# A linear-attention and feed-forward kernel on one core: two state buffers, warm-up products in the waits of the first jobs, the split of x a slot later, jobs 8 to 11 in the blocks of 512 tokens

### What is the reference?

```python
# attention: B, H, S, D = 4, 8, 768, 48; alpha between 0.8 and 1
for t in range(S):
    state = alpha[:, :, t, :, None] * state + np.einsum('bhd,bhe->bhde', k[:, :, t], v[:, :, t])
    y[:, :, t] = np.einsum('bhd,bhde->bhe', q[:, :, t], state)
x = y.transpose(0, 2, 1, 3).reshape(B * S, H * D)          # 3072 tokens x 384
# layer 1: d_model 384, d_ff 2048
h = x @ w_in;  g = np.maximum(0.01 * h, h);  x = g @ w_out
# layer 2, same sizes, its own weights
h = x @ w_in;  g = np.where(h > 0, h, np.exp(np.minimum(h, 0)) - 1);  out = g @ w_out
```

### Which lines change?

`state_in` gets two buffers, by the job's parity, so that `carry_state(d)` waits for the result of job d - 2 and no longer of job d - 1. TensorE's warm-up products (on `restart`, into a bank that is free) are put at three more places ahead of the first slot: 2, 3 and 1. The first products of slots 0 and 1 go tile of x by tile of x. ScalarE copies both halves of job 1's result (VectorE took one); it casts weights 4 and 5 after the high parts of slots 0 and 1. Layer 1's `split_x` comes three slots after its job's attend (two before), bounded by the block's end, and behind the low parts of the weights within a slot. `chain_decays` goes with the second `invert`. Jobs 8 to 11 move from slots 27, 31, 35 and 39 to 30, 33, 36 and 39, and job 8 becomes one of the jobs whose states are updated two slots later. Slots 0 to 31 are those of the blocks of 256 tokens.

```diff
-EARLY_SLOTS = (3, 8, 12, 16, 20, 24)
+EARLY_SLOTS = (3, 8, 12, 16, 20, 24, 30, 33, 36, 39)
+LONE_JOBS = 9
...
-    CASTS_BEFORE = 6
+    CASTS_BEFORE = 4 + LAG
...
-        near = d >= 1 + len(EARLY_SLOTS) and d + 1 in JOB_SLOT
+        near = d >= LONE_JOBS - 1 and d + 1 in JOB_SLOT
         ATTEND_AT[JOB_SLOT[d + 1] if near else slot + 3] = d
...
-    LONE_JOBS = FIRST_JOBS + len(EARLY_SLOTS)
...
-                    slot = ATTEND_SLOT[2 * (first + i) + (1 if k else 0)] + 2
+                    slot = min(ATTEND_SLOT[2 * (first + i) + (1 if k else 0)] + 3, STEPS * blk - LAG - 1)
...
-        state_in = sb("state_in", [ROWS, 2, 2, UNIT, ROW_B])
+        state_in = sb("state_in", [ROWS, 2, 2, 2, UNIT, ROW_B])
...
-            copy_y(0)
-            act.wait_ge(y_copied, 1)
-            for to, src in moves(0)[:MOVED_BY_ACT]:
-                nc.scalar.dma_start(to, src).then_inc(x_moved[0], 16)
-            copy_y(1, both=False)
-            act.wait_ge(y_copied, 2)
-            act.wait_ge(other_half_copied, 1)
-            for to, src in moves(1)[:MOVED_BY_ACT]:
-                nc.scalar.dma_start(to, src).then_inc(x_moved[1], 16)
-            for m in range(4, CASTS_BEFORE):
-                cast_weights(m, 0)
+            for d in range(FIRST_JOBS):
+                copy_y(d)
+                act.wait_ge(y_copied, d + 1)
+                for to, src in moves(d)[:MOVED_BY_ACT]:
+                    nc.scalar.dma_start(to, src).then_inc(x_moved[d], 16)
             for j in range(LAG):
                 start_g(j)
                 make_high(j)
+                cast_weights(4 + j, 0)
...
                 def seen(c, half):
-                    return state_in[:, half, :, c, 0:DH]
+                    return state_in[:, d % 2, half, :, c, 0:DH]
...
-                wait(dve, y_ready, d)
+                wait(dve, y_ready, d - 1)
...
             scan_decay(2)
-            copy_other_half(1)
             invert(2, 0)
...
+                for m in DVE_LOWS.get(slot, ()):
+                    make_w_low(m)
                 for blk, i, k in SPLIT_AT.get(slot, ()):
                     split_x(blk, i, k)
-                for m in DVE_LOWS.get(slot, ()):
-                    make_w_low(m)
...
                     scan_decay(READY_SLOT[slot + 3])
-                    chain_decays(READY_SLOT[slot + 3])
...
                     invert(READY_SLOT[slot + 1], 1)
+                    chain_decays(READY_SLOT[slot + 1])
...
-                        found = mm(place_of(u, c, half, head, n), state_in[rows, half, u, c, 0:n], qt[rows, at:at + HALF],
+                        found = mm(place_of(u, c, half, head, n), state_in[rows, d % 2, half, u, c, 0:n], qt[rows, at:at + HALF],
...
-            def first_product(j):
+            def first_product(j, tiles=range(KT)):
...
-                for k in range(KT):
+                for k in tiles:
...
-                last.then_inc(h_ready, 1)
+                if KT - 1 in tiles:
+                    last.then_inc(h_ready, 1)
...
-            def warm_up(products):
+            def warm_up(products, free=h_ps[0]):
 
                 for _ in range(products):
-                    mm(h_ps[0][0:ROWS, 0:2 * P], restart[:, 0:ROWS], restart[:, 0:2 * P], start=True, stop=True)
+                    mm(free[0:ROWS, 0:2 * P], restart[:, 0:ROWS], restart[:, 0:2 * P], start=True, stop=True)
...
             score(0)
             turn_keys(0)
+            warm_up(2)
             update_states(0)
+
+            warm_up(3, o_ps[2])
             score(1)
             turn_keys(1)
+            warm_up(1, a_ps)
             update_states(1)
             attend(0)
             attend(1)
             warm_up(10)
-            for j in range(LAG):
-                first_product(j)
+            for k in range(KT):
+                for j in range(LAG):
+                    first_product(j, (k,))
```

More of the change, by code:

```diff
@@ L226, in feed_forward_on_attention @@
         crossed = sem("crossed")
-        other_half_copied = sem("other_half_copied")
         x_moved = [sem(f"x_moved{i}") for i in range(2)]
@@ L443, in _ @@
             move_y(0)
-            sp.wait_ge(other_half_copied, 1)
             move_y(1)
@@ L553, in copy_turned, with copy_y @@
                 nc.scalar.copy(k_turned[:], turned_bank(d)[:, 0:GROUPS * ROWS]).then_inc(turn_copied, 1)
-            def copy_y(d, both=True):
+            def copy_y(d):
                 act.wait_ge(y_ready, d + 1)
@@ L561, in copy_y @@
                 wait(act, x_moved[d % 2], 16 * MOVES * (d // 2))
-                if both:
-                    nc.scalar.copy(y_half(d, 1), result_of(d, 1))
+                nc.scalar.copy(y_half(d, 1), result_of(d, 1))
                 nc.scalar.copy(y_half(d, 0), result_of(d, 0)).then_inc(y_copied, 1)
@@ L762, in carry_state @@
                 assert steps_done == steps_after(d)
-            def copy_other_half(d):
-                dve.wait_ge(y_ready, d + 1)
-                nc.vector.tensor_copy(y_half(d, 1), result_of(d, 1)).then_inc(other_half_copied, 1)
             def split_x(blk, i, k):
```

### Where does the old version spend its time?

How to read it: one execution, slowest core, us unless ns; L and a number is a source line. 1 busy time by engine, 2 the same in 40 slices (tenths; PEclk the granted TensorE clock), 3 DMA queues, 4 the chain that set the end, 5 groups by cost and what they waited for, 6 DMA issues and landing times.

```text
span 896.3 us, 16792 instructions
## 1 busy us (share of the span) xinstructions
PE 876.8 (98%) x6830; PEld 734.9 (82%) x6830; DVE 496.4 (55%) x923; ACT 295.3 (33%) x557; POOL 65.0 (7%) x64
## 2 busy tenths in 40 slices
PE   7979999999999999999999999999999999999998
PEld 5978888888888888888888888888888888888886
DVE  6788896566556666552124455455454454454443
ACT  2434233223322323322344432322322322322322
POOL 6240000000000000000045400000000000000000
PEclk7899999999999999999999999999999999999999
DMA  7744432223112331200222300200200200200101
GB/s 228 202 121 137 108 93 70 57 71 103 50 50 56 106 72 50 84 11 18 72 70 73 139 1 1 71 0 1 71 1 1 70 1 1 71 1 0 36 1 35
DMA packets 50715, 53.85 MB, mean 60 GB/s; under 512 B 8784, under 2 KB 44368, under 8 KB 50640
## 3 DMA queue, kind: packets, MB, share of 16 engines
q1 hardware_dynamic: 47680, 39.72, 16.2%
q0 software_dynamic: 2304, 12.58, 4.2%
q10 hardware_dynamic: 656, 0.49, 0.2%
HBM read 38.62 MB, written 9.44 MB: 54 GB/s over the span
## 4 chain that ended last, share of the span: by engine, by line
PE 93%; DVE 4%; DMA 1%; issue 1%; SPq 1%; POOL 0%; ACT 0%; DVEq 0%; POOLq 0%
PE h_ps L997 15%; PE o_ps L1012 14%; PE h_ps L999 14%; PE h_ps L998 14%; PE o_ps L1014 14%; PE o_ps L1013 14%; PE s_ps L951 2%; DVE q_k_decay L692 1%; PE s_ps L977 1%; PE s_ps L883 1%; DMA x_raw<-y_pair 1%; PE a_ps L894 1%; PE h_ps L1022 1%; SPq L417 1%; PE a_ps L923 0%
## 5 line engine op out<-in xcount | busy, mean ns | idle before, releaser
L804 DVE TENSOR_TENSOR g_lo<-g,g_hi 128x512 fp32r<-128x512 f32 (+1 forms) x208 | 134.5, 646 | 228.8 <-ACT g_hi L593 82.1
L997 PE MATMUL h_ps<-x_hi,w_hi 128*128 128x512 f32 (+1 forms) x624 | 236.8, 379 | 5.6 <-POOL w_lo L498 3.2
L1012 PE MATMUL o_ps<-g_hi,w_hi 128*128 128x512 f32 (+1 forms) x624 | 234.8, 376 | 0.0
L999 PE MATMUL h_ps<-x_hi,w_lo 128*128 128x512 f32 (+1 forms) x624 | 233.1, 373 | 0.0
L1014 PE MATMUL o_ps<-g_hi,w_lo 128*128 128x512 f32 (+1 forms) x624 | 233.0, 373 | 0.0
L998 PE MATMUL h_ps<-x_lo,w_hi 128*128 128x512 f32 (+1 forms) x624 | 232.9, 373 | 0.0
L1013 PE MATMUL o_ps<-g_lo,w_hi 128*128 128x512 f32 (+1 forms) x624 | 232.9, 373 | 0.0
L997 PEld LDWEIGHTS h_ps<-x_hi,w_hi 128*128 128x128 f32 x624 | 117.8, 189 | 27.1 <-POOL w_lo L498 3.4
L1012 PEld LDWEIGHTS o_ps<-g_hi,w_hi 128*128 128x128 f32 x624 | 117.9, 189 | 21.4
L999 PEld LDWEIGHTS h_ps<-x_hi,w_lo 128*128 128x128 f32 x624 | 117.8, 189 | 20.8
L1014 PEld LDWEIGHTS o_ps<-g_hi,w_lo 128*128 128x128 f32 x624 | 117.8, 189 | 20.8
(11 more groups left out here) (92 smaller groups left out, 457.7 us busy)
## 6 DMA issues: line engine op xcount, KB each, us to landing
w_raw<-w_layers POOLq DMA_DIRECT2D x16, 768.0 KB, 4.7
q_k_decay<-qkd SPq DMA_DIRECT2D x32, 224.0 KB, 4.1
x_raw<-x_mid SPq DMA_DIRECT2D x6, 768.0 KB, 5.9
x_mid<-y_out SPq DMA_DIRECT2D x5, 768.0 KB, 4.6
q_k_decay<-qkd SPq DMA_DIRECT2D x16, 227.5 KB, 3.2
q_k_decay<-qkd SPq DMA_DIRECT2D x32, 112.0 KB, 2.9
x_raw<-y_pair SPq DMA_DIRECT2D x69, 48.0 KB, 2.0
v_t<-v_pairs SPq DMA_DIRECT2D x16, 192.0 KB, 4.3
```

Of the source, the lines that this page charges most:

```text
L804: nc.vector.tensor_tensor(g_lo[:, j % G_SLOTS, 0:n], g[:, s, 0:n], g_hi[:, j % G_SLOTS, 0:n].bitcast(F32), ALU.subtract).then_inc(g_lo_rea ...
L997: mm(ps, w_hi[:, m, cols], x_hi[:, blk % 2, k, 0:n], start=(k == 0), stop=False)
L999: last = mm(ps, w_lo[:, m, cols], x_hi[:, blk % 2, k, 0:n], start=False, stop=(k == KT - 1))
L1012: mm(ps, w_hi[:, m, cols], g_hi[:, s, 0:n], start=(m == 0), stop=False)
```

### How fast was the old version?

| | |
|---|---|
| median of 3 runs | 897.59 us (897.35 to 899.11) |
| the profiled execution | 899.64 us, its span 896.3 us, mean granted TensorE clock 0.99 |
| TensorE (PE) busy | 876.8 us, 98% of the span |
| VectorE (DVE) busy | 496.4 us, 55% |
| ScalarE (ACT) busy | 295.3 us, 33% |
| GpSimd (POOL) busy | 65.0 us, 7% |
| PE busy, 140 to 400 us of the span | 260.00 of 260 us, DVE 161.25 |
| PE busy, 400 to 896 us | 492.68 of 496 us, DVE 222.17 |

### What happened to the run time?

Run time went down by 0.82%.

Over 5 runs of each, the changed kernel takes 890.62 us (889.07 to 893.02) against 898.4 us (897.35 to 899.11): a ratio of 0.9918, 95% interval 0.99 to 0.9936, or about 7.4 us less (898.4 x 0.0082). The forecast was 888 us, range 884 to 893.

A forecast was written before the change was run, and what follows sets the result against it. TensorE was taken to bound the kernel, hardly idling from 140 us on; 4 us from the start, 4 from the first block and 1.5 from the jobs sum to 9.5, so 897.6 - 9.5 gives 888 us, range 884 to 893.

The forecast's parts named there:

- The first block: Blocks of 256 tokens: a later split, behind the weights, takes away 4 us of TensorE's 5.2 us of low-part waits.
- behind the weights: First block: the later split, placed after the weights' low part, should take away most of the waits, 4 of 5.2 us.
- The total: Whole kernel: the gains sum to 9.5 us, 897.6 - 9.5 = 888.1, so 888 us.
- The start: Before the first block: two state buffers, products keeping the clock up and tile-wise order together win 4 us.
- The jobs: 80 to 140 us, TensorE idle 4.0 us: jobs 8 and 9 leave short slots for roomier ones, winning 1.5 us.
- The other side: Jobs 8 to 11: late loads hold TensorE 3.21 us each, 12.8 us back, near 901 us; slower by over 0.2%: 0.05.

### Why was the prediction right, and where its reasons were not?

**The main cause.** TensorE bounds this kernel, and what it gained is almost all idle time (19.5 us before, 13.1 after): in the two profiled executions all 7 us are won by the end of block 0 (at 85 us before, at 78 us in the changed kernel). The largest part is one move on VectorE: the split of job 2's x (128 x 256) went from slot 8 to slot 9. In slot 8 VectorE, which works in program order, stood 3.21 us until the x had come by DMA; a low part of the weights and the next slots' low parts of g lay behind it, and TensorE waited 2.0 and 3.0 us for low parts. The old kernel with the splits' move alone has a ratio of 0.9952 (0.9937 to 0.9967), 4.3 us less; the changed kernel with the splits back where they were has 0.9965 (0.9943 to 0.9986) where the whole change has 0.9918 (0.99 to 0.9936), 4.2 us more. From slot 3's masks to the end of block 0 the three profiled executions with the split in slot 8 took 43.43 to 45.62 us, the five with it in slot 9 took 39.47 to 40.95. Putting the split behind the weights' low part in slot 8 did not help (0.9971): the slot counts, not the order within it.

**The first block, forecast 4 us:** right in cause and size (4.3 us timed). Two details were not right: the forecast named job 3's x, but it is job 2's that VectorE waited for, and "behind the weights" added nothing. And not all of TensorE's 3.0 us came from VectorE's standing: GpSimd's low part also took 3.48 us there, against 1.82 in the changed kernel.

**The total, forecast 9.5 us:** right in direction, 2 us too much against the 7.4 measured (890.62 us lies in the range of 884 to 893). The term that was mis-sized is the start.

**The start, forecast 4 us:** the changed kernel's trace shows 2.2 us at slot 3. The steps given did happen. With two buffers the wait before the second attend shrank (1.74 to 0.46 us), the products in the gaps kept the clock up (1.00 where it was 0.50), and the ten warm-up products took 4.57 us, close to the 4.5 that 6.11 - 1.6 gives; TensorE was done with them 5.26 us earlier, more than the 4 forecast. What failed is that this was taken as the end of the start. The forecast left out the DMA of job 0's x: VectorE waited 1.96 us for it and TensorE 1.85 us for the split, so the first product started only 3.06 us earlier. The transfers themselves were slower too, for a reason that was not tested: between 14 and 30 us of the span the moves of `y_pair` landed 3.7 us after their issue in the median, against 2.1 before. Up to slot 3 another 0.9 us went; 0.49 of it is a wait of TensorE for a high part of g.

Taken out one at a time, neither step shows in the kernel's time: with one buffer again the ratio is 0.9914 (0.9893 to 0.9935), without the extra products 0.9925 (0.991 to 0.994), both within the interval of the whole change. Their traces do show them, since the first product then starts 0.8 us later (27.39 us) and 1.5 us later (28.13 us), behind the ten products and no longer behind x. In the old kernel, which has neither, it starts at 29.69 us, so either alone goes half of the way or more to the 26.63 us of both. From there on x is the limit: the first split starts between 24.95 and 25.73 us in the changed kernel and in all five variants of it. What the two steps are worth together was not run, nor was the tile-wise order by itself. The copy that VectorE gave up did not bring the gain as far as the traces show: in the kernel before, x was split (28.41 us) before TensorE could use it (29.69 us).

**The jobs, forecast 1.5 us:** not settled by the times. With jobs 8 to 11 in their old slots the median is 890.59 us, as with the change, and the ratio 0.9942 with an interval (0.9917 to 0.9968) that reaches from none to more than the forecast. In the traces blocks 1 and 2 together take 131.06 us in the mean of five executions with the new slots and 132.66 in three with the old ones, which is 1.6 us; but two of those three ran at a clock of 0.96 from 100 to 140 us, worth about as much each. The changed kernel's own execution does not show the gain (131.72 against 131.82 before): it entered block 1 with the clock still low after a wait at the end of block 0. Job 8 also did not quite leave the short slots, as the forecast had it: its scores are in slot 30.

**The other side, 901 us:** jobs at three slots' spacing did not hold TensorE. It idles 1.68 us from 80 to 140 us, and from 140 to 400 us it is busy 260.00 of 260 us, as before.

### What carries over to other kernels?

On an engine that works in program order, an operation that waits for a transfer holds back everything written after it. Where other engines live from that engine's later results, put the waiting operation where its data have come: one slot later was worth 4.3 us here, while the order within the slot was worth nothing. Before taking a wait out of a chain, look at what arrives at its end by another way: here the chain got 5.26 us shorter, but the transfer of x let the next product start only 3.06 us earlier. And where two steps shorten the same chain towards such a limit, taking out one at a time can show little of either.

### What was not expected of the hardware?

The granted clock did not answer alike to like waits. TensorE's wait for the states near the end of block 0 was 1.68 us in the changed kernel and 1.58 us with the jobs put back, with the same instructions up to there. The wait ended at 74.33 us in the first and at 72.89 us in the second. Windows of the changed kernel, and then of the kernel with the jobs put back (stretch, length, busy us of matmuls, weight loads, VectorE, ScalarE and GpSimd, granted clock, DMA share, GB/s):

```profile
76.00:78.00 2.00, 2.00 (x13) 2.00 (x12) 1.75 (x7) 0.98 (x4) 0.00 (x0) 0.58 0.12 32
78.00:80.00 2.00, 2.00 (x39) 1.78 (x38) 1.58 (x2) 1.26 (x4) 0.00 (x0) 0.56 0.18 50
```

```profile
74.00:76.00 2.00, 2.00 (x38) 1.92 (x28) 2.00 (x8) 1.01 (x4) 0.00 (x0) 1.00 0.03 8
76.00:78.00 2.00, 2.00 (x45) 1.80 (x44) 1.94 (x4) 1.24 (x6) 0.00 (x0) 1.00 0.23 66
```

In the first TensorE then ran at 0.58 and 0.56 for 4 us, for most of them at 1.2 GHz, the lower of its two levels (2.4 GHz is the other), which costs 1.7 us (2 x 0.42 + 2 x 0.44); in the second it stayed at 1.00. In the same way, the wait of about 1.9 us before the first products was followed by 0.78 and 0.50 with the split put back, and by 1.00 in the changed kernel. So single executions of one kernel can differ by 1.7 us where nothing in the program does, which is enough to hide gains of 1 to 2 us. The clock need not be all of it: the five executions of the changed kernel spread from 889.07 to 893.02 us, and their mean clocks do not put them in order (0.999 at 890.62 us, 0.996 at 889.99).

GpSimd's low part of weight 12 took 3.48 us in the old kernel and in the changed one with the split back in slot 8 behind the weights' low part, and 1.82 to 2.05 us in the other six kernels profiled. Both times a state operation of VectorE, from `state` and `chunk_decay`, ran beside it and took 1.85 us instead of 0.26, ending within 0.2 us of GpSimd's. The Trainium skill (SBUF — State Buffer, "SBUF: two separate sides") says that a VectorE operation with two SBUF inputs and a GpSimd operation that reads SBUF lock each other out for a whole instruction. The traces agree for VectorE's operation, which ended only when GpSimd's did. But they do not show what held GpSimd for the first part of its 3.48 us: a low part of g just ahead, also with two inputs in SBUF, took 0.36 us in the midst of GpSimd's operation both times and was not held.
